# Blocks 0 and 1 of a first expert chosen from 1024 tokens, placed beside the last routing

## The diff under test

The counts of the first eight tiles (1024 tokens) are added up in the phase of the second chunk (first_expert). The expert with the most rows, m, becomes the first, and expert 0 takes its place in the order; base_0, id_f, tab_k, tab_f and id_step carry the swapped order into the weight loads and the tables. Blocks 0 and 1 take their rows from tab_first; they hold rows of the first 1024 tokens alone, so they wait for the scatters of tiles 0 to 7 (s_scattered) and not for the last four (s_end_scattered). TensorE's stream has block 0's two halves around the last phase's ranks and counts, the 60 warming transposes are left out, and the tables are worked out after block 0's share of VectorE. The second half of the first expert's w_lo is now made by VectorE, its w_hi is loaded ahead of the scatters of tiles 5 to 11, and tile 4 is scattered during the MLP's third chunk. The second expert's w_raw waits for the last scatters. x_rows, x_T_hi and x_T_lo lie elsewhere in SBUF. The core of the diff:

```diff
                 if e == 0:
                     sp.wait_ge(s_h_ready, NCH * NF)
                 elif e == 1:
-                    sp.wait_ge(s_x_loaded, 16)
+                    sp.wait_ge(s_end_done, CH)
+                    sp.wait_ge(s_end_scattered, 16 * 2 * (NT - END))
                 else:
+                    if e == 2:
+                        sp.wait_ge(s_routed, 1)
                     sp.wait_ge(s_w1_ready, e - 1)
                     h_end = sp.value_load(tab_hend[0:1, e - 2:e - 1], min_val=1, max_val=2 * NBLK + 1)
                     sp.wait_ge(s_bh_ready, h_end)
-                expert_raw(e, 0)
-                expert_raw(e, 1)
+                expert_raw(e, 0, at)
+                expert_raw(e, 1, at)
                 if e >= 2:
                     sp.wait_ge(s_w2_ready, e - 1)
                     end = sp.value_load(tab_end[0:1, e - 2:e - 1], min_val=1, max_val=NBLK + 1)
                     sp.wait_ge(s_blocks_done, end)
-                expert_raw(e, 2)
-                expert_raw(e, 3)
+                expert_raw(e, 2, at)
+                expert_raw(e, 3, at)
...
-            with pool.Fori(2 * NF, NCH * NF - 1) as m:
+            with pool.Fori(2 * NF, 2 * NF + F_XT) as m:
                 glue(m)
-
-            def expert_hi(e, x):
+            glue(2 * NF + F_XT)
+            scatter(CH)
+            with pool.Fori(2 * NF + F_XT + 1, NCH * NF - 1) as m:
+                glue(m)
+
+            def expert_hi(e, x, at):
                 to = w_hi[:, e % 2, x * QUARTER:(x + 1) * QUARTER].rearrange("p (c f) -> p c f", f=FE if x < 2 else DM)
-                pool.dma_start(to, expert_half(e, x)).then_inc(hi_in[e % 2][x], 16)
...
             def expert_weights(e):
-
+                at = order_of(pool, e)
                 if e == 1:
-                    pool.wait_ge(s_x_loaded, 16)
-                    pool.wait_ge(s_w1_ready, 1)
-                    pool.wait_ge(s_w2_ready, 1)
...
                 else:
+                    if e == 2:
+                        pool.wait_ge(s_routed, 1)
...
+                expert_hi(e, 0, at)
+                expert_hi(e, 1, at)
+                if e == 1:
+                    pool.wait_ge(s_mix_made, 1)
+                    pool.wait_ge(s_w1_ready, 1)
+                    pool.wait_ge(s_w2_ready, 1)
...
+            pool.wait_ge(s_first_known, 1)
+            first_at = order_of(pool, 0)
             pool.wait_ge(s_h_ready, NCH * NF)
+            expert_hi(0, 2, first_at)
+            expert_hi(0, 3, first_at)
             glue(NCH * NF - 1)
-            for t in range(CH, 2 * CH):
+            for t in range(CH + 1, NT):
                 scatter(t)
-            expert_hi(0, 2)
-            expert_hi(0, 3)
-            for t in range(2 * CH, NT):
-                scatter(t)
-            pool.wait_ge(s_mix_made, 1)
-            expert_rest(0, 2)
-            expert_rest(0, 3).then_inc(s_w2_ready, 1)
             for e in range(1, NE):
...
-            end_copy(2)
-            softplus(NPH - 2)
-            r_copy(END + 2)
-            r_copy(END + 3)
-            softplus(NPH - 1)
-            act.wait_ge(s_diff_made, NPH)
-            act.activation(e2[:], diff[:], ACT.Exp).then_inc(s_e2_made, 1)
...
-            act.wait_ge(s_scattered, 16 * 2 * NT)
-            act.wait_ge(s_rows_zeroed, 16)
-            act.wait_ge(s_done_zeroed, 16)
-            act.wait_ge(s_routed, 1)
+            end_copy(2)
+            softplus(NPH - 2)
+            act.wait_ge(s_first_known, 1)
+            act.wait_ge(s_scattered, 16 * 2 * END)
             load_rows(0)
+            r_copy(END + 2)
+            r_copy(END + 3)
             b_xhi(0)
             load_rows(1)
+            softplus(NPH - 1)
+            act.wait_ge(s_diff_made, NPH)
+            act.activation(e2[:], diff[:], ACT.Exp).then_inc(s_e2_made, 1)
+            b_relu(0)
+            b_hhi(0, 0)
+            b_xhi(1)
+            b_hhi(0, 1)
+            act.wait_ge(s_done_zeroed, 16)
+            b_y(0)
+            act.wait_ge(s_routed, 1)
+            act.wait_ge(s_end_scattered, 16 * 2 * (NT - END))
+            load_rows(2)
+            b_relu(1)
+            b_hhi(1, 0)
+            b_xhi(2)
+            load_rows(3)
+            b_hhi(1, 1)
...
+            def first_expert():
+
+
+                ids = iota_e[:, 0, :]
+                link(dve.tensor_copy(count01, ps_o[:, AT_COUNT:AT_COUNT + NE]))
+                link(dve.max(out=top01, in_=count01))
+                link(dve.max_index(out=idx01, in_max=top01, in_values=count01))
+                link(dve.tensor_copy(m_of, idx01[:, 0:1]))
+                dve.tensor_scalar(is_m[:], ids, m_of, None, ALU.is_equal)
+                dve.tensor_scalar(at_0, ids, 0.0, None, ALU.is_equal)
+                dve.tensor_scalar(base_0, m_of, float(CAP), None, ALU.mult)
+                dve.tensor_scalar(tab_first[:, 0:1], m_of, float(CAP), None, ALU.mult)
+                link(dve.tensor_scalar(tab_first[:, 1:2], m_of, float(CAP), float(P), ALU.mult, ALU.add))
+                link(dve.tensor_tensor(swap[:], at_0, is_m[:], ALU.subtract))
+                link(dve.scalar_tensor_tensor(out=id_f, in0=swap[:], scalar=m_of, in1=ids, op0=ALU.mult,
+                                              op1=ALU.add))
+                dve.tensor_scalar(tab_k[:], id_f, float(KC), None, ALU.mult)
+                dve.tensor_tensor(id_step[:, 0:NE - 1], id_f[:, 1:NE], id_f[:, 0:NE - 1], ALU.subtract)
+                dve.tensor_scalar(tab_f[:], id_f, float(FC), None, ALU.mult).then_inc(s_first_known, 1)
...
+            rests(0, 1).then_inc(s_w1_ready, 1)
             choose(NPH - 2)
             one_hots(NPH - 2)
             end_copy(3)
             positions(NPH - 2)
+            b_xlo(0)
             choose(NPH - 1)
             one_hots(NPH - 1)
+            rests(2)
             positions(NPH - 1)
+            rests(3).then_inc(s_w2_ready, 1)
+            blk(0)
             dve.memset(sums[:], 0.0)
             dve.wait_ge(s_counted, 1)
...
-            blk(0)
-
+            blk(1)
             each_block(dve, blk)
...
+                if c == NCH - 2:
+                    for t in range(END):
+                        ins = pe.matmul(ps[:, AT_COUNT:AT_COUNT + NE], ones[:], flat[:, t * NE:(t + 1) * NE], start=(t == 0),
+                                        stop=(t == END - 1))
+
+                        if t == 0:
+                            ins.then_inc(s_blocks_done, 1)
+                        elif t == 1:
+                            ins.then_inc(s_bh_ready, 1)
...
-            r_T(END + 3)
-            r_logits(END + 3)
-            ranks(NPH - 1)
-            flat = ohb[:].rearrange("p t e -> p (t e)")
-            for t in range(NT):
-                ins = pe.matmul(ps_a[:, 0:NE], ones[:], flat[:, t * NE:(t + 1) * NE], start=(t == 0),
-                                stop=(t == NT - 1))
-
-                if t == 0:
-                    ins.then_inc(s_blocks_done, 1)
-                elif t == 1:
-                    ins.then_inc(s_bh_ready, 1)
-            ins.then_inc(s_counted, 1)
-
-
-            pe.wait_ge(s_routed, 1)
-            for x in range(WARM):
-                pe.transpose(ps_s[:, 0:P], ident[:], ident[:])
...
+            def rest_of_block(b, need, at):
+                b_hT(b, 0)
+                b_xT(b + 1)
+                b_hT(b, 1)
+                b_out(b, need, at)
+
+            def counts():
+                flat = ohb[:].rearrange("p t e -> p (t e)")
+                for t in range(NT):
+                    ins = pe.matmul(ps_a[:, 0:NE], ones[:], flat[:, t * NE:(t + 1) * NE], start=(t == 0),
+                                    stop=(t == NT - 1))
+                ins.then_inc(s_counted, 1)
...
+            r_T(END + 3)
+            pe.wait_ge(s_rt_copied, END + 3)
             b_xT(0)
-            blk(0)
+            r_logits(END + 3)
+            b_h(0, 1, 0, (0,))
+            ranks(NPH - 1)
+            counts()
+            b_h(0, 1, 0, (1,))
+            pe.wait_ge(s_pos_made, NPH - 1)
+            rest_of_block(0, 1, 0)
+            b_h(1, 1, 0)
+            rest_of_block(1, 1, 0)
```

More of the change, by code:

```diff
@@ L80, in wout_piece, with expert_half @@
         return wout_d[:, bass.ds(i * (PIECE // DM), PIECE // DM), :]
-    def expert_half(e, x):
+    def expert_half(at_k, at_f, x):
         half_k, half_f = KC // 2, FC // 2
-        return w1_d[e, :, x * half_k:(x + 1) * half_k, :] if x < 2 else w2_d[e, :, (x - 2) * half_f:(x - 1) * half_f, :]
+        if x < 2:
+            return w1_d[:, bass.ds(at_k + x * half_k, half_k), :]
+        return w2_d[:, bass.ds(at_f + (x - 2) * half_f, half_f), :]
     wg_d = w_gate.rearrange("(c p) e -> p c e", p=P)
     wn_d = w_noise.rearrange("(c p) e -> p c e", p=P)
-    w1_d = w1.rearrange("e (c p) f -> e p c f", p=P)
-    w2_d = w2.rearrange("e (f p) d -> e p f d", p=P)
+    w1_d = w1.rearrange("e (c p) f -> p (e c) f", p=P)
+    w2_d = w2.rearrange("e (f p) d -> p (e f) d", p=P)
     CAP = TOK + P
@@ L99, in build_program @@
```

(152 more changed lines are left out.)

7 lines of the change are left out of this document (3 added, 4 removed).

## The program it belongs to

```python
def moe2(x, w_gate, w_noise, noise, w1, w2):          # x: 1536 x 512, after attention and one gated MLP
    logits = x @ w_gate                                 # 8 experts
    noisy_logits = logits + np.log1p(np.exp(x @ w_noise)) * noise
    top2 = np.argpartition(-noisy_logits, 2, axis=1)[:, :2]
    top2_w = softmax(noisy_logits[top2])
    out = np.zeros((N, D))
    for e in range(8):
        for k in range(2):
            mask = top2[:, k] == e
            h = np.maximum(x[mask] @ w1[e], 0.0)        # 512 -> 1024
            out[mask] += top2_w[mask, k, None] * (h @ w2[e])   # 1024 -> 512
    return out
# before it: bucketed attention (2 x 8 heads, 768 x 64), then
# h = x @ w_in; g = h where h >= 1, 0 where h <= -1, else (h + 1)**2 / 4; x = g @ w_out    (512 -> 2048 -> 512)
```

## Baseline

| what | before |
|---|---|
| median of three runs | 953.7 us (952.66 to 954.11) |
| the profiled execution's own time | 957.48 us |
| its span in the trace | 955.7 us |
| TensorE, busy share of the span | 94% |
| VectorE, ScalarE, GpSimd, busy share | 38%, 36%, 38% |
| first product of block 0 (L1497) starts | 587.88 us |
| first product of block 1 starts | 600.52 us |
| last product of the MLP's third chunk (L1363) ends | about 555.8 us |
| GpSimd's last indirect scatter is issued | 576.8 us |
| last gather of y_high is issued | 945.6 us |

### One profiled run, no edit

How to read it: one execution, slowest core, us unless ns; L and a number is a source line. 1 busy time by engine, 2 the same in 40 slices (tenths; PEclk the granted TensorE clock), 3 DMA queues, 4 the chain that set the end, 5 groups by cost and what they waited for, 6 DMA issues and landing times.

```text
span 955.7 us, 12969 instructions
## 1 busy us (share of the span) xinstructions
PE 900.1 (94%) x4202; PEld 712.2 (75%) x4203; DVE 362.8 (38%) x631; ACT 342.1 (36%) x515; POOL 364.2 (38%) x262
## 2 busy tenths in 40 slices
PE   8999999999999999999999977999999999999960
PEld 6567777777668888878887866888888888888850
DVE  5676767786602233233323344111122222222234
ACT  3455555565443344334433431222222222222210
POOL 2013333310126722225312265700521756665455
PEclk9899999999999999999999988999999999999985
DMA  4235444421219899995000197711924789797557
GB/s 100 69 92 142 126 127 125 113 67 39 46 31 281 249 291 291 290 289 163 23 1 1 46 337 244 233 44 44 342 97 171 267 289 356 247 326 244 195 164 264
DMA packets 161166, 164.08 MB, mean 172 GB/s; under 512 B 47876, under 2 KB 117092, under 8 KB 161128
## 3 DMA queue, kind: packets, MB, share of 16 engines
q1 hardware_dynamic: 132856, 96.27, 33.8%
q0 software_dynamic: 19424, 52.43, 17.6%
q10 hardware_dynamic: 8848, 14.88, 4.6%
HBM read 108.35 MB, written 51.95 MB: 168 GB/s over the span
## 4 chain that ended last, share of the span: by engine, by line
PE 87%; DVE 4%; POOL 3%; issue 2%; ACT 2%; DMA 1%; POOLq 0%; DVEq 0%; ACTq 0%
PE ps_po L1521 15%; PE ps_scores L1497 15%; PE ps_po L1301 12%; PE ps_scores L1289 7%; PE ps_ab L1352 4%; PE ps_ab L1351 4%; PE ps_ab L1350 4%; PE ps_scores L1361 4%; PE ps_scores L1363 4%; PE ps_scores L1362 4%; PE ps_scores L1273 4%; PE ps_scores L1506 3%; PE ps_ab L1256 2%; PE ps_ab L1247 1%; PE ps_po L1484 1%
## 5 line engine op out<-in xcount | busy, mean ns | idle before, releaser
L606 POOL TENSOR_TENSOR w_lo<-w_raw,w_hi 128x2048 fp32r<-128x2048 f32 (+1 forms) x46 | 175.8, 3822 | 157.0 <-DMA w_hi<-in_moe_w_dram 51.0
L1301 PE MATMUL ps_po<-probs,v_sums 128*128 128x258 f32 (+1 forms) x384 | 141.2, 491 | 1.6 <-ACT o_sums L808 1.6
L661 POOL TENSOR_TENSOR h_gate<-h_quad,h_over 128x512 f32<-128x512 f32 x48 | 61.7, 1286 | 162.5 <-ACT h_quad L837 162.2
L988 DVE TENSOR_REDUCE row_max<-ps_scores 128x1 f32<-128x768 f32 x96 | 91.6, 956 | 69.8 <-PE ps_scores L1273 69.3
L1301 PEld LDWEIGHTS ps_po<-probs,v_sums 128*128 128x128 f32 x384 | 67.4, 191 | 60.2 <-issue 55.0
L1210 DVE TENSOR_SCALAR h_relu<-ps_scores 128x512 f32<-128x512 f32 x27 | 18.7, 691 | 241.9 <-PE ps_scores L1497 241.9
L796 ACT ACTIVATE probs<-ps_scores 128x768 f32<-128x768 f32 x96 | 77.8, 810 | 81.5 <-PE ps_scores L1289 81.5
L640 POOL TENSOR_TENSOR X_T<-o_sums,row_rinv 64x512 f32<-64x512 f32 (+1 forms) x32 | 35.4, 1125 | 145.8 <-DMA row_rinv<-rr_dram 145.6
L1521 PE MATMUL ps_po<-w_hi,h_T_hi 128*128 x216 | 87.2, 404 | 0.0
L1497 PE MATMUL ps_scores<-w_hi,x_T_hi 128*128 x216 | 84.1, 389 | 1.6 <-DVE x_T_lo L1205 1.6
L1521 PE MATMUL ps_po<-w_lo,h_T_hi 128*128 x216 | 84.5, 391 | 0.0
(11 more groups left out here) (190 smaller groups left out, 1532.1 us busy)
## 6 DMA issues: line engine op xcount, KB each, us to landing
w_raw<-in_moe_w_dram SPq DMA_DIRECT2D x32, 1024.0 KB, 6.8
w_hi<-in_moe_w_dram POOLq DMA_DIRECT2D x30, 1024.0 KB, 7.8
rows_dram<-zero_row SPq DMA_DIRECT2D x1, 26624.0 KB, 96.2
done_dram<-zero_row SPq DMA_DIRECT2D x1, 7936.0 KB, 123.4
x_rows<-rows_dram ACTq DMA_DIRECT2D x29, 256.0 KB, 4.4
done_dram<-y_rows ACTq DMA_DIRECT2D x27, 256.0 KB, 2.5
w_hi<-in_moe_w_in_dram POOLq DMA_DIRECT2D x8, 512.0 KB, 4.9
w_raw<-in_moe_w_in_dram SPq DMA_DIRECT2D x8, 512.0 KB, 3.9
```

What stands on the lines that cost most here:

```text
L606: return pool.tensor_tensor(w_lo[:, slot, bass.ds(at, n)], w_raw[:, slot, bass.ds(at, n)], w_hi[:, slot, bass.ds(at, n)].bitcast(F32), ALU ...
L988: dve.reduce_max(mx[:, h % 2, t:t + 1], s_bank(s), AX_X).then_inc(s_max_made, 1)
L1301: ins = pe.matmul(ps_po[:, at:end], VS[:, n % 2, c, :], Pf[:, g % 3, at:end], start=(c == 0), stop=(c == QT - 1))
```

## Forecast, written ahead of the run

TensorE was taken to bound the kernel's blocks from 588 to 920 us; 15 us won by the earlier start, less 2.5, 1.5 and 1 us, gave 10 us: 953.7 - 10 = 943.7 us, 8 times in 10 between 939.5 and 949.5 us.

## Measured

New time over old: 0.9894, so faster.

The changed kernel takes 943.27 us (median of four runs, 942.6 to 944.01) against 953.38 us before: ratio 0.9894, 95% interval 0.9877 to 0.9911, that is 10.1 us less (8.5 to 11.7).

What follows compares the result with a forecast made beforehand.

Steps and rivals of the forecast that it cites:

- Who bounds the blocks, and that an earlier start is won to the end: From 588 to 920 us TensorE bounds 27 blocks of about 12.4 us without idle time; each microsecond earlier is won.
- Block 0 starts 15 us earlier: Block 0's first product, set by DMA, comes at about 573 instead of 587.88 us: 15 us won.
- A first half block at low clock: Block 0's first half runs at low clock, as long again as its 2.9 us: about 2.5 us lost.
- The last ranks and positions inside block 0: The last ranks and positions, now worked out inside block 0, lose about 1.5 us.
- Six more VectorE operations and the wait of block 1's second half: Six more small VectorE operations, and block 1's second half waiting for tables and mixing factors, lose about 1 us.
- Expert 0 stays first with seven blocks, and GpSimd's later loads move with the blocks: Expert 0 has seven of 27 blocks, so the expert order stays; GpSimd's later weight loads move with the blocks.
- The way to the other side: x_rows landing at 585 us hold up VectorE's last choice, scatters and tables; blocks stop after the first: about 957 us.

## Afterwards

### Why the prediction came out near in its sum, though steps of it missed

The main cause of the gain is that the first two blocks of the first expert run before the tables, in time in which TensorE had been idle or had only turned warming tiles (3.0 us busy of 11.5 us from 566 to 577.5 us, then 8.4 us of warming). With the loads of the second expert's weights held until block 2's rows had landed, the kernel took 938.5 us with these two blocks early, and 952.7 us with them behind the tables and the warming tiles back: 14.3 us. Not all of it need be the place of the blocks: in the late kernel TensorE turned tiles for 4.7 us after the first rows were there, in part while VectorE still made w_lo, and what fewer tiles would give was not tried. The other runs put the parts in a row: the kernel before takes 953.9 us; a choice of the experts that VectorE begins one step earlier in the MLP brings it to 951.2 us; the rest of the rearrangement, with the blocks late, to 952.7 us; the early blocks to 938.5 us; and the second expert's weights, which the change lets begin ahead of block 2's rows, take it back up to 943.3 us. That is 10.6 us less, where the change itself was measured at 10.1 us (8.5 to 11.7).

The forecast was 943.7 us, in a range of 939.5 to 949.5 us; 943.27 us were measured. The steps one by one, from the two traces. Where the two are set side by side, times are counted from the first w_raw load, which waits for the MLP's last h (543.38 us before, 540.01 us after), as what lies ahead of it varies:

- **Who bounds the blocks, and that an earlier start is won to the end.** It held. From 600.5 to 908 us TensorE is busy 307.5 of 307.5 us, and in no run did later weights make it wait there. A slip beside it changes nothing: the forecast let the blocks end at 920 us, which makes 12.3 us for each of 27; they end at about 923 us, and the trace has 12.4 us for each. It also read the warming as lasting until the first x_rows were there; they were there 2.7 us before its end (583.2 and 585.9 us).
- **Block 0 starts 15 us earlier, at about 573 us, set by the last needed scatter at 565 to 568 us and x_rows at 571 us.** The cause was right and the size too small. The start came 17.7 us earlier (26.8 us behind the first w_raw load, not 44.5 us), where 573 us is 29.6 us behind it. The last of the scatters for the first eight tiles was issued at 553.71 us and landed in 6.75 us, at 560.5 us, its rows in 2.7 us, at 564.2 us. So the scatters landed 20.5 us behind the first w_raw load, where the forecast has 22 to 25 us, and the rows 24.2 us, where it has 27.6 us. The six scatters behind the two 1 MB w_hi loads on GpSimd's queue did take longer, 7.3 us (median) against 5.3 us for the eight that stood there before; whether these loads are the cause was not tried alone. But one tile fewer is scattered there, so the last was issued 13.7 and not 16.4 us behind the first w_raw load.
- **A first half block at low clock, 2.5 us lost.** It held: 5.28 us against 2.85 us for the same 12 matmuls, 2.4 us. The granted clock was 0.51 from 564.98 to 571.90 us, the level of 1.2 GHz, though TensorE had been idle for only 1.76 of the 8 us from 558 to 566 us. By the Trainium skill, page "TensorE: Matmul & The Clock Gate", Part 1, the array has two levels, 1.2 and 2.4 GHz, and falls to the lower after idle time; the trace agrees on the levels, and here TensorE had not stood idle for long before.
- **The last ranks and positions inside block 0, about 1.5 us.** Smaller: ranks and counts take 0.6 us (572.08 to 572.68), and the wait for the positions costs nothing, as they were done at 573.3 us, before block 0's second half had ended.
- **Six more VectorE operations and the wait of block 1's second half, about 1 us.** This step failed, as it named the wrong cause and a size that was too small. The tables were ready at 584.1 us and the mixing factors at 588.07 us, almost in time for block 1's second half: with the transfer below out of the way TensorE waited 0.3 us for them. What cost time was that transfer, for which the sum had no term: block 0's x_rows were put at the 2.6 us of the trace before, and those of block 2, which it did not price, took 7.82 us. They are asked for at 584.79 us, right behind two w_hi loads of 1 MB (580.18 us) and a w_raw load (583.12 us), which the change lets begin before the rows. TensorE waited 4.3 us and ran the next matmuls slower (granted clock 0.50 from 592.65 to 595.70 us); from the end of block 0 to the end of block 1 it took 18.3 us (582.52 to 600.83 by the y_rows copies) where later blocks take 12.4 us: 5.9 us lost, not 1. With the weights held until these rows had landed, the load took 2.6 us, block 1 12.7 us (582.50 to 595.23) and the kernel 938.5 us. By the Trainium skill, page "DMA: Bandwidth & Descriptors", section "Issuing engines are not separate DMA queues", transfers started by ScalarE, SyncE or GpSimd run on the same 16 DMA engines and interleave. The trace agrees: three issuing queues, engines busy 0.97 of the 7.8 us, and a load of 256 KB three times as long.
- **The choice of the experts one step earlier.** The forecast left it out. It takes away two waits of TensorE at the ranks in the MLP, 1.9 us in the trace; alone in the kernel before it was worth 2.7 us (ratio 0.9965, 0.9951 to 0.9978). Put back in the changed kernel it cost 4.1 us (943.3 to 947.4 us), and why that is more than 2.7 us stays open.
- **Expert 0 stays first with seven blocks, and GpSimd's later loads move with the blocks.** The trace fits it: the third expert's first w_hi is issued at 656.4 us, right after the first layer of the seventh block, as before.
- **The way to the other side, rows that land at 585 us and hold up VectorE's last choice.** It did not come about: the rows landed at 564.2 us, and the last choice began at 567.3 us.

So that the sum was this near is partly luck, as misses cancelled: 2.7 us more at the start, 2.0 us in the MLP and 0.9 us less for the ranks stood against 4.9 us more in block 1. By the traces: 17.7 - 2.4 - 0.6 is 14.7 us, less 5.9 us is 8.8 us (9.0 us from the first w_raw load to block 2's first product), and with the 2.0 us in the MLP that makes 11.0 us, against 10.1 us (8.5 to 11.7) in the timed runs.

That the remaining rearrangement (swapped order, w_hi ahead of scatters, w_lo by VectorE) brings nothing by itself is seen in the kernel with all of the change but the blocks' place, and the second expert's weights held: 952.7 us, no less than the 951.2 us of the kernel before with the early choice alone. It is what lets the blocks go forward, not a gain. Which of its parts costs the 1.5 us was not tried.

### What to carry to other kernels

Where an engine warms or waits while tables are worked out, look for work whose inputs are already known without them; here two blocks known from two thirds of the tokens were worth 14 us, of which at most 4.7 us may be warming that ran too long. So look also whether the warming outlasts what it waits for. Then look at what the earlier start sets free: bulk loads whose wait was tied to the old order now begin beside a small load on the critical path, and one more semaphore wait on each of the two weight queues, which holds the bulk until the small load has landed, was worth 5 us. A transfer's time from a quiet stretch is not its time in a full one: add up what else is under way at its new place first.

### What the runs showed of the hardware

A load of 256 KB from DRAM took 2.6 us with little else under way (DMA share 0.37 over it) and 7.8 us with the engines at 0.97; in the run with the blocks put back alone it took 8.72 us. The windows of the changed kernel and of the one with the weights held, over just this load, give the busy time of TensorE, its weight loads, VectorE, ScalarE and GpSimd, then the granted clock, the DMA share and GB/s:

```profile
584.80:592.60 7.80, 3.51 (x18) 2.71 (x16) 4.31 (x19) 1.18 (x2) 0.00 (x0) 0.99 0.97 368
```

```profile
585.10:588.00 2.90, 2.90 (x16) 2.38 (x15) 2.62 (x16) 0.60 (x1) 0.00 (x0) 1.00 0.37 90
```

An idle time of a few microseconds can cost twice. Behind the 4.3 us wait for these rows the granted clock was 0.50 until 595.7 us, and matmuls that took 0.39 us at full clock took 0.63 us. A shorter wait did not always do it: with the blocks put back alone, TensorE waited 1.9 us for block 1's rows and kept its clock, and 3.0 us for block 2's and lost it about 1 us behind its return. First the changed kernel, then the two stretches behind these waits:

```profile
592.65:595.70 3.05, 3.04 (x11) 2.76 (x12) 0.90 (x2) 1.17 (x2) 3.05 (x1) 0.50 0.57 191
```

```profile
592.80:600.00 7.20, 7.19 (x36) 6.11 (x37) 1.29 (x2) 1.66 (x3) 5.30 (x2) 1.00 0.91 288
608.20:612.00 3.80, 3.78 (x16) 3.13 (x17) 1.38 (x2) 1.17 (x2) 1.93 (x1) 0.65 0.30 78
```
